# One fused attention and mixture-of-experts kernel: first q and k pieces, shorter masks, the flag moved to GpSimd, and identity turns on TensorE at the start

## The chip, the cores and the metric

The kernel runs on one core of a Trainium2 chip. The metric is the device time of one execution in microseconds (us), as the median of several runs. An execution has a profile: one run of the program taken by the hardware profiler, with a start and a duration for each instruction of each engine and for each DMA packet. The engines are TensorE (PE in the rows, PEld its weight loads), VectorE (DVE), ScalarE (ACT), GpSimd (POOL) and SyncE (SP). A "q" behind a name (SPq, ACTq, DVEq) is that engine's sequencer.

## What is computed

Three layers, one behind the other. The first is attention with a window of keys and some sink keys:

```python
scores = scale * np.matmul(q, k.transpose(0, 1, 3, 2))      # 4 x 8 heads, 768 x 768
is_sink = pos[None, :] < int(n_sink)
rel = pos[:, None] - pos[None, :]
in_window = (rel >= 0) & (rel < int(window))
scores = np.where(is_sink | in_window, scores, -1000000000.0)
...
attn = np.matmul(softmax(scores), v)                        # rows: (4*768, 512)
```

The second is a routed layer: each of the 3072 rows goes to the expert with the largest logit of `x @ w_gate + modality_bias[modality_id]`, of 8 experts, and becomes `gate * (relu(x @ w1[e]) @ w2[e])`. The third is `relu`-like: `h = max(x @ w1, x @ w2, x @ w3)`, then `h @ w_out`. `n_sink` (4) and `window` (128) are inputs, so the kernel reads them on the chip.

## The kernel before

*Tiling.* The 32 heads are 16 pairs; a pair's 768 queries are 6 tiles of 128 (`QT`). A unit `n` is one tile of one pair, and a batch `k` is two units; there are 96 units and 48 batches (`NB`). A unit needs only its own and the previous tile of keys and 8 sink columns, so its window of scores is 128, 256 or 264 columns wide (`win_of`), and the masks of three windows serve all units. After the attention come the routing, the first expert's tiles, a loop over the other experts' tiles, and the third layer. Only the attention's beginning is touched here.

*Five instruction streams.* Each engine has its own block, and semaphores order them; a `wait_ge` at the head of an engine's queue holds everything behind it. `step(...)` is an instruction that is waited for before the next one.

*SP* (line 320 on) loads q, k and v of pairs 0 and 1 in order, and then a pair whenever `qk_free` and `values_done` say that a buffer is free.

*ScalarE* first issues the DMA of the limits (`limits_i`, L924), does one `Exp`, waits for `to_rows_cleared` and issues the gate weights (L933, into `to_rows`), the modality bias and ids. Then it waits for `near_ready`, reads the flag `near` and branches.

*GpSimd* makes the identity, the key and query positions (`key_at`, `query_at`, counted in `windows_made`), `own_block`, clears `to_rows`, and makes other constants (`consts_made`). Later it spreads sinks and scatters rows.

*VectorE* computes for each window `rel = query - key` and `kept = rel >= 0` (`causal`, L1165 and L1166). When the limits are there it casts them (L1353) and makes `bounds` of them: column 0 is `n_sink`, column 1 `window`. Five steps make `near_i`, the flag that the limits fit the narrow windows (L1361 to L1365). `make_mask(t)` (L1170 to L1172) makes a window's mask; `mask(k)` adds the mask to a batch's scores out of PSUM and takes the row minimum (L1182). Order: `causal` of all three, bounds, flag, `make_mask(0)`, `make_mask(1)`, `mask(0)`, branch on the flag, `make_mask(2)`, `mask(1)`, `mask(2)`, then the loop over batches.

*TensorE* does `scores(0)`, waits for `near_ready`, branches, and then `scores(1)` (behind `masked_ready` 4, since its two units use banks 0 to 3 as `scores(0)` does), `turn_probs(0)`, `scores(2)`; it waits for the gate weights (`gate_w_loaded`) and `consts_made`, and enters the loop: `turn_probs(k+1)`, `to_row(k-1)`, `sinks(k)`, `scores(k+3)`, `values(k)`. `turn_probs` (L583) transposes the exponentials by a product with the identity, into banks 4 and 7. In the loop's first round `turn_probs(1)` waits until ScalarE has copied the turned tiles of batch 0 (`pT_kept`).

*ScalarE in the loop*: `exps(0)`, `exps(1)`, `keep_pT(0)`, then for each batch `exps(k+2)` (L907) and `keep_pT(k+1)` (L916). `exps` of a unit needs its `masked_ready`, and `mask` of a unit needs the `exp_done` of the unit two before it.

Of the kernel before, what the change touches and what calls it, by code (L numbers as in the profile page):

```python
# [12 lines left out]
P = 128  # L13


SK = 8


def build_program(nc, q_t, k_t, v_p, v_s, limits_in, mod_t, dims, w_gate, modality_bias, w1, w2,
# [44 lines left out]
    with ctx:  # L64
        def sem(name):
            return ctx.enter_context(nc.semaphore(name))
# [177 lines left out]
        qk_free = sem("qk_free")  # L244
# [61 lines left out]

        def key_tiles(t):
            return (t,) if t == 0 else (t - 1, t)
# [11 lines left out]
        def _(sp):  # L320
# [8 lines left out]
            for g in range(2):  # L329
                load_qk(g)  # L330
                load_v(g)
# [65 lines left out]
        def _(pool):  # L397
# [23 lines left out]
            for i in range(4):  # L421
# [5 lines left out]
                                    base=SROWS - 1, pattern=[[SROWS, P // SROWS]], channel_multiplier=-1))  # L427

# [130 lines left out]
        def _(pe):  # L559
            def scores(k):  # L560
                if k >= 2:
                    pe.wait_ge(masked_ready, 4 * (k - 1) + 4)
                for n in (2 * k, 2 * k + 1):
                    g, t = divmod(n, QT)
                    if t == 0:
                        pe.wait_ge(qk_loaded[g % 2], 32 * (g // 2) + 32)
                    for hd in range(2):
                        rows = slice(D * hd, D * hd + D)
                        pe.matmul(bank[2 * (n % 2) + hd][:, 0:win_of(t)], qT[g % 2][rows, t * P:(t + 1) * P],  # L569
                                  kT[g % 2][rows, win_at(t):win_at(t) + win_of(t)], start=True, stop=True  # L570
                                  ).then_inc(scores_ready, 1)
# [61 lines left out]

            pe.wait_ge(ident_made, 1)
            scores(0)
            pe.wait_ge(near_ready, 1)
# [185 lines left out]
            with pe.If(near > 0):  # L822
                pe.wait_ge(masked_ready, 4)
                scores(1)
                turn_probs(0)
                scores(2)
                pe.wait_ge(gate_w_loaded, 32)
                pe.wait_ge(consts_made, 1)
                for k in range(NB):
                    b, c = divmod(k, BPB)  # L830
                    if k + 1 < NB:
                        turn_probs(k + 1)
                    if b and c == RANK + 1:
                        pe.wait_ge(ranks_read, b)
                    if k:
                        to_row(k - 1)
                    sinks(k)
                    if k + 3 < NB:
                        scores(k + 3)
                    if b and c == RANK:  # L840

                        pe.wait_ge(rows_kept, 2 * k + 1)
                        ranks(b - 1)
                    values(k)
                tail(NB - 1)
# [50 lines left out]
        def _(act):  # L896
# [34 lines left out]
            act.wait_ge(to_rows_cleared, 1)  # L931
            for hd in range(2):
                act.dma_start(to_rows[D * hd:D * hd + D, :, 2 * D + E * hd:2 * D + E * hd + E],  # L933
                              w_gate.rearrange("(a b d) e -> b d a e", b=2, d=D)[hd, :, :, :]).then_inc(gate_w_loaded, 16)
            act.dma_start(bias_in[:, :, :], modality_bias.rearrange("(o m) e -> o m e", o=1)
                           .broadcast_to([P, 2, E])).then_inc(consts_loaded, 16)
            act.dma_start(mod_i[:, :, :].rearrange("p t w -> p (t w)"), mod_t.bitcast(I32)).then_inc(consts_loaded, 16)
# [210 lines left out]
        def _(dve):  # L1148
# [13 lines left out]
            def causal(t):  # L1162
                n = win_of(t)
                dve.wait_ge(windows_made, t + 1)
                step(dve.tensor_scalar(rel[:, t, 0:n], key_at[:, t, 0:n], -1.0, query_at[:, t:t + 1], ALU.mult, ALU.add))  # L1165
                step(dve.tensor_scalar(kept[:, t, 0:n], rel[:, t, 0:n], 0.0, None, ALU.is_ge))  # L1166

            def make_mask(t):
                n = win_of(t)
                step(dve.scalar_tensor_tensor(kept[:, t, 0:n], rel[:, t, 0:n], bounds[:, 1:2], kept[:, t, 0:n], ALU.is_lt, ALU.mult))  # L1170
                step(dve.scalar_tensor_tensor(kept[:, t, 0:n], key_at[:, t, 0:n], bounds[:, 0:1], kept[:, t, 0:n], ALU.is_lt, ALU.max))
                step(dve.tensor_scalar(masks[:, t, 0:n], kept[:, t, 0:n], -NEG, NEG, ALU.mult, ALU.add))  # L1172

            def mask(k):

                for n in (2 * k, 2 * k + 1):
# [3 lines left out]
                    for hd in range(2):  # L1180
                        dve.wait_ge(scores_ready, 2 * n + hd + 1)
                        dve.tensor_tensor_reduce(  # L1182
                            out=masked[n % 2][:, hd, 0:win_of(t)], in0=bank[2 * (n % 2) + hd][:, 0:win_of(t)],
# [176 lines left out]

            step(dve.tensor_scalar(fits[:, 0:1], bounds[:, 0:1], float(SK), None, ALU.is_le))  # L1361
            step(dve.tensor_scalar(fits[:, 1:2], bounds[:, 1:2], float(P + 1), None, ALU.is_le))
            step(dve.tensor_scalar(fits[:, 2:3], bounds[:, 1:2], 1.0, None, ALU.is_ge))
            step(dve.tensor_reduce(fits[:, 0:1], fits[:, :], AX.X, ALU.min))
            dve.tensor_copy(near_i[:, :], fits[:, 0:1]).then_inc(near_ready, 1)  # L1365
# [399 lines left out]
```

## Time and profile before

| | us |
|---|---|
| median of 3 runs (947.0 to 948.47) | 948.44 |
| the profiled execution's own time | 946.36 |
| its span, first to last instruction | 944.7 |

| engine | busy us | share of the span |
|---|---|---|
| TensorE (matmul) | 916.1 | 97% |
| VectorE | 384.1 | 41% |
| ScalarE | 309.9 | 33% |
| GpSimd | 136.8 | 14% |

The attention takes about the first 200 us of the span. A chain of waits follows the last instruction back to what released it, step by step; a timeline lists instructions in order of time, with the idle time before one and what ended it in brackets; a table by stretch gives busy times and the granted TensorE clock (1.00 is 2.4 GHz, 0.50 is 1.2 GHz).

### The profile page before, as it was taken

The numbers are of one execution on the slowest core, as the hardware profiler recorded it, in microseconds if no ns is written. First come the engines' busy times: TensorE is split into PE (matmuls) and PEld (weight loads), VectorE is DVE, ScalarE is ACT, GpSimd is POOL, SyncE is SP. The second block draws the span as 40 slices with busy tenths as digits, with TensorE's granted clock in tenths as the row PEclk, the third lists the DMA queues.
The fourth block names the chain that finished last, engine by engine and source line by source line (L and its number), as shares of the span: only waits on it lengthen the run. The fifth ranks groups of instructions, "written<-read, shape, count | busy, mean of one in ns | idle before, by whom it ended". The sixth has DMA issues, their size and how long they took to land.

```text
span 944.7 us, 15327 instructions
## 1 busy us (share of the span) xinstructions
PE 916.1 (97%) x5140; PEld 747.4 (79%) x5140; DVE 384.1 (41%) x1176; ACT 309.9 (33%) x759; POOL 136.8 (14%) x228
## 2 busy tenths in 40 slices
PE   5999999989999999999999899999999999999996
PEld 3787878755888888888888688888888888888885
DVE  6778787857422226322225743023122122121220
ACT  5777777745111115111113612112112112112111
POOL 3111322232222222220001000100100001001001
PEclk9999999999999999999999999999999999999999
DMA  4455744276411114511111300101101000000001
GB/s 144 156 187 179 244 131 154 97 251 242 154 56 45 39 40 133 178 45 44 44 44 46 115 1 15 75 1 50 40 0 56 33 0 22 23 1 34 12 1 47
DMA packets 31230, 75.06 MB, mean 79 GB/s; under 512 B 4880, under 2 KB 6976, under 8 KB 31168
## 3 DMA queue, kind: packets, MB, share of 16 engines
q1 hardware_dynamic: 20624, 46.41, 15.0%
q0 software_dynamic: 8992, 26.80, 8.1%
q10 hardware_dynamic: 1552, 1.10, 0.4%
q8 instruction: 31, 0.51, 0.2%
q14 instruction: 31, 0.25, 0.1%
HBM read 52.77 MB, written 21.52 MB: 79 GB/s over the span
## 4 chain that ended last, share of the span: by engine, by line
PE 93%; DVE 3%; DMA 1%; issue 1%; POOL 1%; ACT 0%; DVEq 0%; POOLq 0%
PE bank L649 23%; PE bank L647 23%; PE bank L648 23%; PE bank L569 5%; PE bank L616 4%; PE bank L583 4%; PE bank L591 2%; PE bank L676 2%; PE bank L713 1%; PE bank L604 1%; PE bank L642 1%; PE bank L704 1%; PE bank L772 1%; DMA x_sorted<-x_rows,pos 1%; DVE masked L1182 1%
## 5 line engine op out<-in xcount | busy, mean ns | idle before, releaser
L649 PE MATMUL bank<-yT_hi,m_lo 128*128 128x512 f32 x432 | 168.7, 391 | 0.0
L647 PE MATMUL bank<-yT_hi,m_hi_b 128*128 128x512 f32 x288 | 112.0, 389 | 0.0
L648 PE MATMUL bank<-yT_lo,m_hi_b 128*128 128x512 f32 x288 | 112.0, 389 | 0.0
L1591 DVE TENSOR_TENSOR b_sb<-bank,a_sb 128x512 f32<-128x512 f32 x36 | 24.9, 691 | 193.0 <-PE bank L649 193.0
L649 PEld LDWEIGHTS bank<-yT_hi,m_lo 128*128 128x128 f32 x432 | 81.5, 189 | 17.0
L1079 ACT ACTIVATE gT_hi<-g_sb 128x512 fp32r<-128x512 f32 x36 | 22.8, 632 | 199.9 <-DVE g_sb L1594 199.9
L551 POOL DMA_INDIRECT out<-o_sb,marks_by_row x24 | 23.3, 972 | 384.4 <-ACT o_sb L1094 329.7
L647 PE MATMUL bank<-w_hi,xT_hi 128*128 128x512 f32 x192 | 76.2, 397 | 0.0
L647 PE MATMUL bank<-w_hi,hT_hi 128*128 128x512 f32 x192 | 75.9, 396 | 0.0
L649 PE MATMUL bank<-w_hi,xT_lo 128*128 128x512 f32 x192 | 74.9, 390 | 0.0
L649 PE MATMUL bank<-w_hi,hT_lo 128*128 128x512 f32 x192 | 74.9, 390 | 0.0
L648 PE MATMUL bank<-w_lo,xT_hi 128*128 128x512 f32 x192 | 74.8, 390 | 0.0
L648 PE MATMUL bank<-w_lo,hT_hi 128*128 128x512 f32 x192 | 74.8, 389 | 0.0
L1182 DVE CUSTOM_DVE_ANT_0 masked<-bank,masks 128x264 f32<-128x264 f32 (+1 forms) x192 | 67.0, 404 | 15.9 <-PE bank L569 15.6
L569 PE MATMUL bank<-kT,qT 64*128 64x264 f32 (+2 forms) x384 | 53.8, 400 | 10.6 <-DMA kT<-in_k_t 7.2
L648 PEld LDWEIGHTS bank<-yT_lo,m_hi_b 128*128 128x128 f32 x288 | 54.1, 188 | 11.3
L647 PEld LDWEIGHTS bank<-yT_hi,m_hi_b 128*128 128x128 f32 x288 | 54.1, 188 | 11.2
L647 PE MATMUL bank<-yT_hi,m_hi_a 128*128 128x512 f32 x144 | 56.7, 394 | 2.0 <-DVE yT_lo L1573 2.0
L648 PE MATMUL bank<-yT_lo,m_hi_a 128*128 128x512 f32 x144 | 56.7, 394 | 0.0
L647 PE MATMUL bank<-mo_hi,gT_hi 128*128 128x512 f32 x144 | 56.5, 392 | 0.0
L907 ACT ACTIVATE probs_a<-masked,row_min 128x264 f32<-128x264 f32 (+2 forms) x96 | 46.3, 484 | 29.6 <-DVE row_min L1182 29.4
L649 PE MATMUL bank<-mo_hi,gT_lo 128*128 128x512 f32 x144 | 56.1, 389 | 0.0
(227 smaller groups left out, 1577.4 us busy)
## 6 DMA issues: line engine op xcount, KB each, us to landing
w_sb<-in_moe_w SPq DMA_DIRECT2D x5, 2048.0 KB, 10.4
xr<-x_sorted POOLq DMA_DIRECT2D x28, 256.0 KB
y_dense<-y POOLq DMA_DIRECT2D x26, 256.0 KB, 2.3
kT<-in_k_t SPq DMA_DIRECT2D x16, 400.0 KB, 6.8
qT<-in_q_t SPq DMA_DIRECT2D x16, 384.0 KB, 5.7
v_in<-in_v_p SPq DMA_DIRECT2D x16, 384.0 KB, 2.9
yr<-y_dense SPq DMA_DIRECT2D x6, 1024.0 KB, 6.5
m_sb<-in_moe_w SPq DMA_DIRECT2D x6, 768.0 KB
```

The costliest lines, as they stand in the source:

```text
L551: pool.indirect_dma_start(out=out[:, :], out_offset=bass.IndirectOffsetOnAxis(ap=marks_by_row[:, g * GT + t, 1:2], axis=0), in_=o_sb[:, t, ...
L569: pe.matmul(bank[2 * (n % 2) + hd][:, 0:win_of(t)], qT[g % 2][rows, t * P:(t + 1) * P], kT[g % 2][rows, win_at(t):win_at(t) + win_of(t)], ...
L583: mm = pe.transpose(bank[(4, 7)[n % 2]][:, col:col + P], probs[n % 4][:, hd, at:at + P], ident[:, :])
L591: pe.matmul(bank[5][:, u * PW:(u + 1) * PW], oT[:, u * P:(u + 1) * P], to_rows[:, k // BPP % PPB, :], start=True, stop=True).then_inc(rows ...
L616: mm = pe.matmul(bank[6][D * hd:D * hd + D, n % 2 * P:n % 2 * P + P], v_in[g % 2][:, tile, D * hd:D * hd + D], pT[n % 4][:, col:col + P], ...
L647: pe.matmul(psum, a_hi, b_hi, start=first, stop=False)
L648: pe.matmul(psum, a_hi, b_lo, start=False, stop=False)
L649: return pe.matmul(psum, a_lo, b_hi, start=False, stop=last)
L907: last = act.activation(probs[n % 4][:, hd, 0:win_of(t)], masked[n % 2][:, hd, 0:win_of(t)], ACT.Exp, bias=row_min[:, n % 2, hd:hd + 1], s ...
L1079: act.activation(gT_hi[:, f, :], g_sb[:, f % 2, :], ACT.Copy).then_inc(gT_hi_made, 1)
L1182: dve.tensor_tensor_reduce(out=masked[n % 2][:, hd, 0:win_of(t)], in0=bank[2 * (n % 2) + hd][:, 0:win_of(t)], in1=masks[:, min(t, 2), 0:wi ...
L1591: dve.tensor_tensor(b_sb[:, f % 2, :], bank[b0 + 1][:, :], a_sb[:, f % 2, :], ALU.max).then_inc(b_kept, 1)
```

## The change

- SP loads the first 256 columns of q and k of pair 0 in transfers of their own (`qk_first`), then the rest. It also issues the gate weights, bias and ids, which ScalarE issued, behind a wait for `to_rows_cleared`.
- GpSimd computes the flag, in six instructions, behind a wait for `bounds_made` and ahead of clearing `to_rows`. VectorE's five steps for it go.
- `causal`'s second step makes `rel` the larger of itself and -1.0e6 times itself, so one comparison with the window covers both sides, and `make_mask` has two steps instead of three.
- Units 2 and 3 put their scores into banks 4, 7, 5 and 6, so `scores(1)` waits for no mask. TensorE does `scores(1)` ahead of the flag and `scores(2)` ahead of `turn_probs(0)`, which waits for all masks of batch 1.
- TensorE transposes the identity 14 times ahead of `scores(0)`, 12 times ahead of `scores(1)` and 8 times ahead of `turn_probs(0)` (`keep_warm`); nothing reads the results.

```diff
+        def score_bank(n, hd):
+            return (4, 7, 5, 6)[2 * n - 4 + hd] if n in (2, 3) else 2 * (n % 2) + hd
@@ block.sync
-            for g in range(2):
-                load_qk(g)
-                load_v(g)
+            FIRST = 2 * P
+            sp.dma_start(qT[0][:, 0:FIRST], q_t[0, :, 0:FIRST]).then_inc(qk_first, 16)
+            sp.dma_start(kT[0][:, 0:FIRST], k_t[0, :, 0:FIRST]).then_inc(qk_first, 16)
+            sp.dma_start(qT[0][:, FIRST:S], q_t[0, :, FIRST:S]).then_inc(qk_loaded[0], 16)
+            sp.dma_start(kT[0][:, FIRST:KW], k_t[0, :, FIRST:KW]).then_inc(qk_loaded[0], 16)
+            load_v(0)
+            load_qk(1)
+            load_v(1)
+            sp.wait_ge(to_rows_cleared, 1)
+            for hd in range(2):
+                sp.dma_start(to_rows[...], w_gate...).then_inc(gate_w_loaded, 16)
+            sp.dma_start(bias_in[:, :, :], modality_bias...).then_inc(consts_loaded, 16)
+            sp.dma_start(mod_i[...], mod_t...).then_inc(consts_loaded, 16)
@@ block.gpsimd, behind own_block and ahead of the memset of to_rows
+            pool.wait_ge(bounds_made, 1)
+            pool.tensor_scalar(fits[:, 0:1], bounds[:, 0:1], float(SK), None, ALU.is_le)
+            pool.tensor_scalar(fits[:, 1:2], bounds[:, 1:2], float(P + 1), None, ALU.is_le)
+            step(pool.tensor_scalar(fits[:, 2:3], bounds[:, 1:2], 1.0, None, ALU.is_ge))
+            step(pool.tensor_tensor(fits[:, 0:1], fits[:, 0:1], fits[:, 1:2], ALU.mult))
+            step(pool.tensor_tensor(fits[:, 0:1], fits[:, 0:1], fits[:, 2:3], ALU.mult))
+            pool.tensor_copy(near_i[:, :], fits[:, 0:1]).then_inc(near_ready, 1)
@@ block.tensor
             def scores(k):
                 if k >= 2:
-                    pe.wait_ge(masked_ready, 4 * (k - 1) + 4)
+                    pe.wait_ge(masked_ready, 4 if k == 2 else 4 * k)
                 for n in (2 * k, 2 * k + 1):
                     g, t = divmod(n, QT)
-                    if t == 0:
+                    if n == 0:
+                        pe.wait_ge(qk_first, 32)
+                    if n == 2 or t == 0 and g:
                         pe.wait_ge(qk_loaded[g % 2], 32 * (g // 2) + 32)
...
+            def keep_warm(count, at):
+                for _ in range(count):
+                    pe.transpose(bank[at][:, 3 * P:4 * P], ident[:, :], ident[:, :])
             pe.wait_ge(ident_made, 1)
+            keep_warm(14, 6)
             scores(0)
+            keep_warm(12, 6)
+            scores(1)
             pe.wait_ge(near_ready, 1)
...
             with pe.If(near > 0):
-                pe.wait_ge(masked_ready, 4)
-                scores(1)
+                scores(2)
+                pe.wait_ge(masked_ready, 6)
+                keep_warm(8, 4)
+                pe.wait_ge(masked_ready, 8)
                 turn_probs(0)
-                scores(2)
                 pe.wait_ge(gate_w_loaded, 32)
@@ block.scalar
-            act.wait_ge(to_rows_cleared, 1)
-            (the four act.dma_start of gate weights, bias and ids)
@@ block.vector
             def causal(t):
...
-                step(dve.tensor_scalar(kept[:, t, 0:n], rel[:, t, 0:n], 0.0, None, ALU.is_ge))
+                step(dve.scalar_tensor_tensor(rel[:, t, 0:n], rel[:, t, 0:n], -1.0e6, rel[:, t, 0:n], ALU.mult, ALU.max))
             def make_mask(t):
                 n = win_of(t)
-                step(dve.scalar_tensor_tensor(kept..., rel..., bounds[:, 1:2], kept..., ALU.is_lt, ALU.mult))
-                step(dve.scalar_tensor_tensor(kept..., key_at..., bounds[:, 0:1], kept..., ALU.is_lt, ALU.max))
-                step(dve.tensor_scalar(masks[:, t, 0:n], kept[:, t, 0:n], -NEG, NEG, ALU.mult, ALU.add))
+                step(dve.tensor_scalar(kept..., rel..., bounds[:, 1:2], NEG, ALU.is_ge, ALU.mult))
+                step(dve.scalar_tensor_tensor(masks..., key_at..., bounds[:, 0:1], kept..., ALU.is_ge, ALU.mult))
...
             step(dve.tensor_tensor(bounds[:, :], bounds[:, :], bounds_hi[:, :], ALU.add))
-            (the five steps of fits and near_i)
+            dve.sem_inc(bounds_made, 1)
             make_mask(0)
             make_mask(1)
```

## Rows read from the trace of the kernel before

**Rows 1.** The page, part 4: the chain's shares of the span by engine.
```profile
PE 93%; DVE 3%; DMA 1%; issue 1%; POOL 1%; ACT 0%; DVEq 0%; POOLq 0%
```

**Rows 2.** The chain of waits, 0 to 30 us: start us, us, what.
```profile
1.03 4.82 DMA limits_i<-in_limits
...
5.95 0.98 DVE limits L1353
...
7.56 0.17 DVE bounds L1359
...
8.51 0.15 DVE near_i L1365
...
12.22 2.13 PE bank L569 x8
14.35 1.47 PE bank L583 x6
```

**Rows 3.** Timeline, 8 to 18 us: start us, us, engine line, operation, [idle before <-releaser].
```profile
10.97 0.29 DVE L1182 CUSTOM_DVE_ANT_0 masked<-bank,masks 128x128 f32<-128x128 f32 x1
...
12.23 0.49 DVE L1170 SCALAR_TENSOR_TENSOR kept<-rel,bounds,kept 128x264 f32<-128x264 f32 x1
...
13.64 0.43 DVE L1182 CUSTOM_DVE_ANT_0 masked<-bank,masks 128x264 f32<-128x264 f32 x1
...
14.47 0.52 ACT L907 ACTIVATE probs_b<-masked,row_min 128x264 f32<-128x264 f32 x1 [1.09 <-DVE row_min L1182]
...
17.58 1.07 PE L583 MATMUL bank<-ident,probs_b 128*128 128x128 f32 x8 [0.55 <-ACT pT_a L916]
```

**Rows 4.** Mask lines, 0 to 20 us: ns min/median/max, first and last start.
```profile
L1165 DVE TENSOR_SCALAR rel<-key_at,query_at x3: 286/357/430, 2.1 to 3.6; 128x128 f32<-128x128 f32 x1, 128x256 f32<-128x256 f32 x1, 128x264 f32<-128x264 f32 x1
...
L1171 DVE SCALAR_TENSOR_TENSOR kept<-key_at,bounds,kept x3: 352/484/494, 9.0 to 12.8; 128x128 f32<-128x128 f32 x1, 128x256 f32<-128x256 f32 x1, 128x264 f32<-128x264 f32 x1
```

**Rows 5.** GpSimd's groups by form and timeline, 0 to 30 us.
```profile
L454 POOL TENSOR_TENSOR sink_cols<-sinkT,own_block 128x128 f32<-128x128 f32 x4 | 1.6, 399 | 11.7 <-DVE sinkT L1192 11.5
...
4.38 0.58 POOL L429 MEMSET to_rows<- 128x576 f32 x1
...
8.55 0.15 POOL L447 IOTA marks<- 128x24 int32 x1 [0.17 <-POOL tile_no L445]
```

**Rows 6.** Gate weights in the timeline; two DMA issue rows, KB, us to landing.
```profile
5.04 1.40 ACTq L933 DMA_DIRECT2D to_rows<-in_moe_w_gate  x2
...
to_rows<-in_moe_w_gate ACTq DMA_DIRECT2D x2, 8.0 KB, 6.4
...
v_sink<-in_v_s SPq DMA_DIRECT2D x16, 64.0 KB, 2.9
```

**Rows 7.** DMA queues, 3.0 to 3.5 us: packets, MB, share of 16 engines.
```profile
q1 hardware_dynamic: 28, 0.09, 49.2%
q10 hardware_dynamic: 28, 0.00, 2.6%
```

**Rows 8.** DMA queues, 5.5 to 6.0 us.
```profile
q1 hardware_dynamic: 56, 0.18, 88.7%
```

**Rows 9.** Table by stretch, 11 to 12 us: last columns PEclk, DMA share, GB/s.
```profile
11.00:12.00 1.00, 0.00 (x0) 0.00 (x0) 1.00 (x7) 0.49 (x3) 0.00 (x0) 1.00 0.04 6
```

**Rows 10.** Timeline of GpSimd and VectorE; L1198's ns min/median/max.
```profile
6.69 0.20 POOL L437 MEMSET ones<- 128x128 f32 x1
...
184.85 1.00 POOL L462 DMA_INDIRECT x_sorted<-x_rows,pos  x1 [2.52 <-DVE pos L1302]
...
185.44 0.38 DVE L1198 TENSOR_SCALAR sum_eps<-row_sum 128x4 f32<-128x4 f32 x1
...
L1198 DVE TENSOR_SCALAR sum_eps<-row_sum x48: 125/128/380, 18.1 to 194.7; 128x4 f32<-128x4 f32 x48
```

**Rows 11.** Timeline of TensorE at 530 us; a stretch with granted clock.
```profile
530.61 1.96 PE L772 MATMUL bank<-ident,yr 128*128 128x128 f32 x16 [1.59 <-issue]
...
534.80:538.20 3.40, 3.40 (x9) 2.61 (x9) 3.40 (x7) 3.40 (x8) 0.00 (x0) 0.51 0.79 270
```

More of the change, by code:

```diff
@@ L243, in build_program @@
         qk_loaded = [sem(f"qk_loaded{i}") for i in range(2)]
-        qk_free = sem("qk_free")
+        qk_free, qk_first = sem("qk_free"), sem("qk_first")
+        bounds_made = sem("bounds_made")
         v_loaded = [sem(f"v_loaded{i}") for i in range(2)]
@@ L327, in load_v @@
                 sp.dma_start(v_sink[g % 2][:, :], v_s[g, :, :]).then_inc(v_loaded[g % 2], 16)
-            for g in range(2):
-                load_qk(g)
-                load_v(g)
+            FIRST = 2 * P
[8 more added lines that the diff above has]
+            for hd in range(2):
+                sp.dma_start(to_rows[D * hd:D * hd + D, :, 2 * D + E * hd:2 * D + E * hd + E],
+                             w_gate.rearrange("(a b d) e -> b d a e", b=2, d=D)[hd, :, :, :]).then_inc(gate_w_loaded, 16)
+            sp.dma_start(bias_in[:, :, :], modality_bias.rearrange("(o m) e -> o m e", o=1)
+                          .broadcast_to([P, 2, E])).then_inc(consts_loaded, 16)
+            sp.dma_start(mod_i[:, :, :].rearrange("p t w -> p (t w)"), mod_t.bitcast(I32)).then_inc(consts_loaded, 16)
             def rows(w):
@@ L568, in scores @@
                         rows = slice(D * hd, D * hd + D)
-                        pe.matmul(bank[2 * (n % 2) + hd][:, 0:win_of(t)], qT[g % 2][rows, t * P:(t + 1) * P],
+                        pe.matmul(bank[score_bank(n, hd)][:, 0:win_of(t)], qT[g % 2][rows, t * P:(t + 1) * P],
                                   kT[g % 2][rows, win_at(t):win_at(t) + win_of(t)], start=True, stop=True
@@ L930, in _ @@
             act.sem_inc(o_free, 1)
-            act.wait_ge(to_rows_cleared, 1)
[L932 to L937, printed above, removed]
             act.wait_ge(near_ready, 1)
@@ L1165, in causal, with mask @@
                 step(dve.tensor_scalar(rel[:, t, 0:n], key_at[:, t, 0:n], -1.0, query_at[:, t:t + 1], ALU.mult, ALU.add))
-                step(dve.tensor_scalar(kept[:, t, 0:n], rel[:, t, 0:n], 0.0, None, ALU.is_ge))
+                step(dve.scalar_tensor_tensor(rel[:, t, 0:n], rel[:, t, 0:n], -1.0e6, rel[:, t, 0:n], ALU.mult, ALU.max))
             def make_mask(t):
                 n = win_of(t)
-                step(dve.scalar_tensor_tensor(kept[:, t, 0:n], rel[:, t, 0:n], bounds[:, 1:2], kept[:, t, 0:n], ALU.is_lt, ALU.mult))
-                step(dve.scalar_tensor_tensor(kept[:, t, 0:n], key_at[:, t, 0:n], bounds[:, 0:1], kept[:, t, 0:n], ALU.is_lt, ALU.max))
-                step(dve.tensor_scalar(masks[:, t, 0:n], kept[:, t, 0:n], -NEG, NEG, ALU.mult, ALU.add))
-            def mask(k):
-                for n in (2 * k, 2 * k + 1):
+                step(dve.tensor_scalar(kept[:, t, 0:n], rel[:, t, 0:n], bounds[:, 1:2], NEG, ALU.is_ge, ALU.mult))
+                step(dve.scalar_tensor_tensor(masks[:, t, 0:n], key_at[:, t, 0:n], bounds[:, 0:1], kept[:, t, 0:n], ALU.is_ge, ALU.mult))
+            def mask(k, units=2):
+                for n in (2 * k, 2 * k + 1)[-units:]:
                     t = n % QT
@@ L1182, in mask @@
                         dve.tensor_tensor_reduce(
-                            out=masked[n % 2][:, hd, 0:win_of(t)], in0=bank[2 * (n % 2) + hd][:, 0:win_of(t)],
+                            out=masked[n % 2][:, hd, 0:win_of(t)], in0=bank[score_bank(n, hd)][:, 0:win_of(t)],
                             in1=masks[:, min(t, 2), 0:win_of(t)], scale=-SCALE, scalar=3.0e38, op0=ALU.add, op1=ALU.min,
@@ L1359, in _ @@
             step(dve.tensor_tensor(bounds[:, :], bounds[:, :], bounds_hi[:, :], ALU.add))
[L1361 to L1365, printed above, removed]
+            dve.sem_inc(bounds_made, 1)
             make_mask(0)
```

## The prediction, made before the result was known

> **What bounds the kernel now.** I read the chain of waits first, over the whole span: TensorE carries 93% of it [rows 1]. Nothing in the change removes a multiply of the later stages, so the only time it can give back lies where TensorE is not yet the chain. That is the beginning. The chain of the first 20 us [rows 2] starts with the DMA of the four limit words (lands at 5.85), goes through VectorE's cast (0.98), the bounds (ready at 7.73), the five steps of the flag (8.66) and the masks, and then alternates between engines. The timeline of the same stretch [rows 3] gives the milestones of before: first masking of scores at 10.97, masks for the third window from 12.23, `mask(1)` at 13.64, `exps(1)` at 14.47, and the second batch of turns, `turn_probs(1)`, at 17.58, which waits for ScalarE's copy of the first. The reader should see that every step up to 17.58 hangs on the one before. From there on queues are full and everything downstream is started by events (`qk_free`, `values_done`, `star_ready`), none by a clock: a shift of `turn_probs(1)` should be a shift of the end.
>
> **The change part by part.** All starts are against before's trace.
>
> *Masks and flag on VectorE.* `causal` keeps two instructions per window and stays ahead of the limits (its last window starts at 3.6 [rows 4]; with 0.36 and a dearer second step of 0.49 it is over before 5). Behind the bounds the five flag steps leave: 8.66 - 7.73 = 0.93. `make_mask` falls from three instructions to two: a tensor_scalar with a pointer operand, priced by L1165 (0.29, 0.36 to 0.43), and a scalar_tensor_tensor by L1171 (0.35, 0.48, 0.49) [rows 4], with 0.03 between steps; the new `sem_inc` I put at 0.1 (between 0 and one small step, 0.15 [rows 2]). So `mask(0)` starts at 7.73 + 0.1 + (0.29 + 0.35) + (0.36 + 0.48) + 4 x 0.03 = 9.43, 1.54 earlier. `mask(0)` with the branch took 12.23 - 10.97 = 1.26, so the third mask starts at 10.69, takes 0.40 + 0.49 + 0.06, and `mask(1)` starts at 11.64: **2.0 earlier** [rows 3]. `exps(1)`, the copy and `turn_probs(1)` follow by the same 2.0, to 15.58, if nothing else becomes late.
>
> *The limits' DMA.* In the slice 3.0 to 3.5 the two queues moved 28 packets each, one of SP's for one of ScalarE's [rows 7]; when the limits were through, SP's queue alone moved 56 in such a slice [rows 8]. So a limits packet and the 3 KB row it alternates with took twice the time of a row alone: 16 x 0.5 / 56 = 0.14 for the row, 0.29 for the pair, and 128 packets over 16 engines are 8 pairs. The first pieces of q and k have rows of 1 KB, a third; if the row's part falls in proportion, 8 x 0.095 = 0.76 is saved. The packet times in this stretch are uneven, so I take 0.6, with ends 0 and 0.9.
>
> *The cast.* It took 0.98 at 5.95 where another cast took 0.15 [rows 2], and it ended at 6.93, just behind GpSimd's memset of `ones` at 6.89 [rows 10], where GpSimd paused. The same coincidence stands at 185.44: a VectorE step of 0.13 median took 0.38 and ended within 0.03 of GpSimd's 184.85 + 1.00 [rows 10]. In the new order GpSimd is parked at `bounds_made` then, so I take 0.6 off, ends 0 and 0.83. The reverse is a cost: GpSimd's flag, `to_rows` and constants now run beside `make_mask`. Nearest rows for that: 0.25 lost per hit (0.38 against 0.13), 0.83 for the cast. I take +0.3, ends 0 and +1.5. The Trainium skill's GPSIMD Engine Reference, Key points, says the engine shares its SBUF interfaces with VectorE and names two-port modes and two-input instructions as what contends. By that rule 0.83 would leave the cast and the scalar_tensor_tensor steps would be the ones to pay; the sum would be 0.2 lower and its contention end the more likely. The trace agrees with it at the two steps above; it doesn't show it on `make_mask`, which ran when GpSimd was done.
>
> *The flag on GpSimd.* Six instructions on one or two columns. No such row exists; bounds are an iota of 24 columns, 0.15, and a 128-column tensor_tensor, 0.40 [rows 5], with three step returns that I estimate at 0.07 each: 1.1 to 2.6, taken as 1.5 (nearer the iota, whose size is nearer). Ready at 7.73 + 0.1 + 1.5 = 9.3; VectorE asks at 10.69, ScalarE at 9.43 + 0.5, TensorE behind `scores(1)`. Cost nothing; at the upper end about 0.6 on ScalarE, which then still starts `exps(1)` in time.
>
> *What is queued behind it.* GpSimd's wait holds `to_rows` (memset of 0.58) and all constants behind it: `to_rows` cleared at 10.0, and the rest, which before ran from the memset's end at 4.96 to 8.70 [rows 5], ends at 13.8. TensorE asks for `consts_made` at 15.58: free, with 1.8 of cover. SP now waits for `to_rows_cleared` and issues the gate weights: 0.7 each [rows 6], so the second is issued from 10.7. Landing costs 2.9 on a quiet queue (v_sink) and 6.4 in before's crowded one [rows 6]: 13.6 or 17.1, against 15.58. Before, SP's backlog and these small loads were through soon after 11 [rows 9], so I take the quiet price. The later pairs of q and k wait for `qk_free`, which comes later than SP is done. ScalarE's four issues go; it was waiting anyway.
>
> *TensorE.* First pieces, two banks more and 26 identity turns bring `scores(1)` and `scores(2)` ahead of `turn_probs(0)`. Before, 8 score instructions took 2.13 at 12.22 and 6 turns 1.47 (0.245 each), while 8 turns at 17.58 took 1.07 (0.134) [rows 2, 3]: half speed, then full. The wait for the scores of `mask(2)` thus leaves the chain. Eight turns at 0.134 are 1.07 from the third unit's masking (11.64 + 0.7), then six are 0.8: over at 14.2, before ScalarE ends `exps(1)` at 14.5. Nothing, if the clock is full.
>
> **Sum:** -2.0 - 0.6 - 0.6 + 0.3 = **-2.9 us**; ends -3.7 and -0.5. The profiled execution took 946.36 (span 944.7 and 1.66 around it), so it would take 943.5. The median of the runs shown is 948.44, 2.1 above it; the same difference gives **945.5**.
>
> **The rivals.**
> *Gate weights late.* SP's two small loads price like before's: landed at 17.1, and TensorE stands at `gate_w_loaded`. The bounds' earlier 0.9 still shift it, so 1.4 is left: 947.1. For it: 6.4 is what these very loads took. Against: SP's backlog is over when they start.
> *The clock stays at half speed.* At 0.245 the 40 turns up to the end of `turn_probs(0)` are 9.8, the three scores 1.6 (by its columns, 0.73 of the others') + 2.1 + 2.1: 15.6 of queue, begun at about 2.0 (the identity is made ahead of VectorE's first step at 2.1 [rows 4]), over at 17.6 against 15.82 before. Of these 1.8 about 1.0 is hidden, since before ScalarE came to the copy only behind `exps(1)`, at 14.47 + 4 x 0.52: 0.8 later, 949.2. If it falls only after `scores(1)`, the eight and six turns take 3.4 and 1.2 is left of the gain: 947.2. For it: 16 turns from 530.61, behind 1.59 of idle time, were followed by a granted clock of 0.51, the 1.2 GHz level, from 534.8 [rows 11]. Against: the rise before 17.58 came behind 2.13 of scores and 1.47 of turns without a gap [rows 2, 3]. The chance is 0.13, since turns were a large part of that work. The Trainium skill's TensorE: Matmul & The Clock Gate, Part 4, states that the full clock doesn't engage for transposes, which aren't counted as work in the same way; by that rule the 26 turns at the beginning would warm nothing and this rival would be the forecast, at 949.2. The rise before 17.58 neither proves nor excludes it.
> *The flag is dear on GpSimd* (the slower side). Every engine's branch, and the gate weights, wait for it. With p for one instruction, `turn_probs(1)` starts at 7.8 + 6p + 0.2 + 0.7 + 0.7 + 2.9 + 0.2; it is late from p = 0.85 and costs 2.1 at p = 1.2: 950.5. For it only GpSimd's 1.00 for a descriptor step [rows 10]; against it [rows 5].
> *Nothing arrives*: a later stage swallows the shift, 948.4. The chain shows no wait on anything fixed in time.
>
> **How the numbers follow.** Forecast 0.66, late gate weights 0.10, clock 0.13, dear flag 0.04, nothing 0.07. About 0.2% (1.9 us) is what a measurement of this kernel can tell from no change. The forecast alone spans 944.7 to 947.9; with the runs' own spread of 0.7 at the low end, 944.0. The high end goes to 948.4 to take in late gate weights, the mild clock case and the nothing case. Most but not all of the forecast lies beyond 1.9 (0.85 of it, 0.56), and 0.02 of the others: faster 0.58, same 0.36, slower 0.06.
>
> **What would show it.** Right: the cast shorter and earlier, `mask(0)` starting below 9, `exps(1)` below 12.5, `turn_probs(1)` below 15.6 with its wait on ScalarE's copy, and the same distance from there to the end. Wrong: `turn_probs(1)` waiting for `to_rows`; turns of 0.21 or more at `turn_probs(0)`; VectorE's masks beginning after GpSimd's flag; `make_mask` steps stretched beside GpSimd.

## The result, and the profile after

The changed kernel takes 942.1 us as the median of 5 runs (940.47 to 942.65), the kernel before, run beside it, 947.0 (946.07 to 948.47): a ratio of 0.994, 95% interval 0.9924 to 0.9956. So it is faster, by 4.9 us, where 2.9 was forecast. The profiled execution of after took 940.47 (span 938.6) against 946.36 (944.7). Executions of either kernel differ by some 1.7 us according to whether the granted clock falls to half once in a later stage, so shifts are read below at points of the beginning, above all at `turn_probs(1)`, at `turn_probs(2)` and at the first x turn, the first product of the second layer.

First VectorE in the timeline of after, 3.9 to 11 us (start, duration, engine line, operation), then ScalarE and TensorE of the same stretch and the first x turn of after and of before:

```profile
3.97 0.43 DVE L1196 SCALAR_TENSOR_TENSOR rel<-rel 128x264 f32<-128x264 f32 x1
4.45 0.17 DVE L1382 CAST limits<-limits_i 128x4 f32<-128x4 int32 x1
...
5.26 0.16 DVE L1388 TENSOR_TENSOR bounds<-bounds,bounds_hi 128x2 f32<-128x2 f32 x1
...
7.19 0.29 DVE L1211 CUSTOM_DVE_ANT_0 masked<-bank,masks 128x128 f32<-128x128 f32 x1
...
9.44 0.43 DVE L1211 CUSTOM_DVE_ANT_0 masked<-bank,masks 128x264 f32<-128x264 f32 x1
```

```profile
8.34 0.40 ACT L944 ACTIVATE probs_a<-masked,row_min 128x128 f32<-128x128 f32 x1 [5.37 <-DVE row_min L1211]
...
10.28 0.52 ACT L944 ACTIVATE probs_b<-masked,row_min 128x264 f32<-128x264 f32 x1
```

```profile
1.80 3.25 PE L664 MATMUL bank<-ident 128*128 128x128 f32 x14 [1.80 <-POOL ident L423]
4.98 1.65 PE L596 MATMUL bank<-kT,qT 64*128 64x128 f32 x8
6.57 1.53 PE L664 MATMUL bank<-ident 128*128 128x128 f32 x12
...
10.29 1.09 PE L664 MATMUL bank<-ident 128*128 128x128 f32 x8 [0.21 <-DVE row_min L1211]
11.22 0.82 PE L610 MATMUL bank<-ident,probs_a 128*128 128x128 f32 x6
13.39 1.06 PE L610 MATMUL bank<-ident,probs_b 128*128 128x128 f32 x8 [1.35 <-ACT pT_a L953]
...
16.14 1.09 PE L610 MATMUL bank<-ident,probs_a 128*128 128x128 f32 x8
...
197.64 0.65 PE L677 MATMUL bank<-ident,xr 128*128 128x128 f32 x4 [1.54 <-DMA xr<-x_sorted]
```

```profile
202.07 0.66 PE L642 MATMUL bank<-ident,xr 128*128 128x128 f32 x4 [1.88 <-DMA xr<-x_sorted]
```

The same points side by side; the cast, the first masking, `mask(1)`, `exps(1)` and `turn_probs(1)` of before are in [rows 2, 3]:

| us | before | after | moved |
|---|---|---|---|
| cast of the limits starts | 5.95 | 4.45 | -1.50 |
| bounds ready | 7.73 | 5.42 | -2.31 |
| `mask(0)` | 10.97 | 7.19 | -3.78 |
| `mask(1)` | 13.64 | 9.44 | -4.20 |
| `exps(1)` | 14.47 | 10.28 | -4.19 |
| `turn_probs(1)` | 17.58 | 13.39 | -4.19 |
| `turn_probs(2)` | 20.67 | 16.14 | -4.53 |
| first x turn | 202.07 | 197.64 | -4.43 |

In after the cast no longer waits for the limits. They landed 3.3 us after their issue at 1.02, and the cast follows the last step of `causal` (3.97 + 0.43 = 4.40). With the first rows at 1 KB the limits landed 3.0 to 3.3 after issue in nine executions of this document, and in the eight of them that have the change's `causal` the cast started at 4.44 or 4.45. So an earlier landing would bring nothing more here.

What the beginning gained, the rest of the attention kept: from `turn_probs(1)` to the first x turn are 184.5 before and 184.25 after. From the first x turn to the end of the span are 742.6 before and 741.0 after. That last 1.7 is not of the change; the stretch in which before ran at half the granted clock [rows 11] ran at full clock in after's profile (below: busy times by engine, then the clock, DMA share, GB/s). Variants of either kernel below have 741.0 to 741.6 without that fall and 742.6 to 742.8 with it.

```profile
534.80:538.20 3.40, 3.40 (x17) 2.81 (x16) 3.40 (x7) 3.31 (x3) 0.00 (x0) 1.00 0.57 220
```

GpSimd and the gate weights in after: the flag's first and last step, the memset behind it, SP's issue, and landing (KB, us from issue):

```profile
5.67 0.27 POOL L447 TENSOR_SCALAR fits<-bounds 128x1 f32<-128x1 f32 x1 [1.21 <-DVEq L1389]
...
7.27 0.18 POOL L452 CAST near_i<-fits 128x1 int32<-128x1 f32 x1
7.39 0.57 POOL L454 MEMSET to_rows<- 128x576 f32 x1
```

```profile
8.04 1.40 SPq L344 DMA_DIRECT2D to_rows<-in_moe_w_gate  x2
...
to_rows<-in_moe_w_gate SPq DMA_DIRECT2D x2, 8.0 KB, 2.7
```

The second of the two is issued at about 8.7 and landed by 11.5, 1.9 ahead of `turn_probs(1)`, which waits for ScalarE's copy `pT_a`, as before.

### The profile page after: what moved, and what is told of

It is laid out like the page before. It is cut to its first block, busy times and chain, and to the rows that moved or that the text cites. A ratio compares the mean times of both kernels' runs of the same rounds, so it can differ in the third digit from the quotient of the medians.

```text
span 938.6 us, 15397 instructions
## 1 busy us (share of the span) xinstructions
PE 918.2 (98%) x5174; PEld 750.3 (80%) x5174; DVE 382.1 (41%) x1168; ACT 309.9 (33%) x759; POOL 138.2 (15%) x234
## 4 chain that ended last, share of the span: by engine, by line
PE 93%; DVE 3%; issue 1%; DMA 1%; POOL 1%; ACT 0%; DVEq 0%; POOLq 0%
PE bank L682 23%; PE bank L684 23%; PE bank L683 23%; PE bank L596 4%; PE bank L643 4%; PE bank L610 4%; PE bank L618 3%; PE bank L711 2%; PE bank L748 1%; PE bank L631 1%; PE bank L677 1%; PE bank L739 1%; PE bank L807 1%; DVE masked L1211 1%; DMA x_sorted<-x_rows,pos 1%
## 5 line engine op out<-in xcount | busy, mean ns | idle before, releaser
L683 PE MATMUL bank<-mo_lo,gT_hi 128*128 128x512 f32 x144 | 56.0, 389 | 0.0
L1056 ACT ACTIVATE xT_hi<-bank 128x512 fp32r<-128x512 f32 x25 | 15.3, 613 | 121.7 <-PE bank L677 121.7
```

What stands on the lines that cost most here:

```text
L683: pe.matmul(psum, a_hi, b_lo, start=False, stop=False)
```

## The experiments

Under test is the prediction's sum: the limits' landing, the cast and the shorter masks each shift the chain, and TensorE costs nothing while its clock is full. Rivals are named with each. All but the last run are a single execution each. In the traces without a fall of the clock on the way, the time from `turn_probs(2)` to the first x turn lies between 181.1 and 182.4, so a shift of the first x turn is read together with the earlier points.

### The landing of the limits

*Pair 0 loaded whole*, with all else of the change kept:

```diff
-            (first 256 columns of q and k on qk_first, the rest on qk_loaded[0])
+            load_qk(0)
...
-                    if n == 0:
-                        pe.wait_ge(qk_first, 32)
-                    if n == 2 or t == 0 and g:
+                    if t == 0:
```

> The changed kernel with q and k of pair 0 loaded whole again (rows of 3 KB), TensorE waiting for the whole of both. Theory A, the limits land late because each of their packets alternates with a long row: limits land at about 5.85 instead of 4.35, the cast starts at 5.95, and the second batch of turns (13.39 in the changed kernel) starts near 14.9. Theory B, the earlier landing has another cause (the small loads taken off ScalarE's queue, for one): limits at 4.35 and the second turns within 0.2 of 13.4.

*First pieces of 512 columns*: `FIRST = 4 * P` in place of `2 * P`, so rows of 2 KB in place of 1 KB.

> The changed kernel with first pieces of 512 columns (rows of 2 KB) instead of 256. If the length of the rows sets the limits' landing, it falls between 4.35 and 5.85, near 5.1, and the second turns start near 14.1. If it is the splitting itself that helps (shorter transfers, more of them), the landing stays at 4.35 and the second turns at 13.4.

The row of the limits' DMA in after and with whole loads (KB, us from issue to landing):

```profile
limits_i<-in_limits ACTq DMA_DIRECT2D x1, 2.0 KB, 3.3
```

```profile
limits_i<-in_limits ACTq DMA_DIRECT2D x1, 2.0 KB, 5.3
```

All are issued at 1.02 to 1.04. The landing grows with the rows that SP's queue carries beside it: 1 KB 3.0 to 3.3, 2 KB (the 512 columns) 3.9, 3 KB 4.8 to 5.3 (4.8 in the kernel before [rows 2], 5.3 here). So the first pieces are the cause, not some other part of the change. That it is the length of their rows and not their size, which grows with it, rests on the packets of the two queues, 28 for 28 in before [rows 7]; no run separates the two. `turn_probs(1)` came at 13.97 with 512 columns. With whole loads the cast started at 6.41 and `turn_probs(1)` at 16.24, both later than I had put them, the second also because q and k were late there too and the clock fell (below).

*The split alone*, on the kernel before (SP's loads and `qk_first` as in the change, nothing else):

> The kernel before, with only the first 256 columns of q and k of pair 0 loaded as pieces of their own. Theory A: limits land near 4.35, the cast starts near 4.45, masking starts 1.5 earlier than 10.97 (9.5), and up to 0.8 earlier still (8.7) if the cast meets a pause of GpSimd; the second turns start at 15.3 to 16.1 instead of 17.58. Theory B: limits at 5.85, masking at 10.97, second turns at 17.58.

The limits landed 3.2 after issue and the cast took 0.17 at 4.31. But `turn_probs(1)`, at 16.38, came later than the 15.3 to 16.1 that I had put, and the first x turn is at 200.90, only 1.17 earlier than before. Two VectorE steps beside two GpSimd steps show where the rest of it went (starts and durations):

```profile
4.51 0.51 DVE L1363 TENSOR_SCALAR bounds<-limits 128x2 f32<-128x2 f32 x1
...
7.48 0.89 DVE L1179 TENSOR_SCALAR masks<-kept 128x128 f32<-128x128 f32 x1
```

```profile
4.38 0.61 POOL L434 MEMSET to_rows<- 128x576 f32 x1
...
7.52 0.77 POOL L449 IOTA all_keys<- 128x768 f32 x1
```

The tensor_scalar of two columns, 0.17 when alone, ended at 5.02 with the memset (4.99); the one of 128 columns, 0.23 in before, ended at 8.37 with the iota (8.29). The scalar_tensor_tensor steps between them took 0.34 and 0.45.

### GpSimd beside VectorE

*Before, with GpSimd held until the cast is over:*

```diff
+            pool.wait_ge(cast_done, 1)
             step(pool.memset(to_rows[:, :, :], 0.0))
...
             step(dve.tensor_copy(limits[:, :], limits_i[:, :]))
+            dve.sem_inc(cast_done, 1)
```

> The kernel before, with GpSimd waiting for the end of VectorE's cast of the limits before it clears its tile for the gate weights; nothing else. If GpSimd's work is what stretches the cast, it takes 0.17 instead of 0.97 at 5.95, masking starts at 10.2 instead of 10.97 and the second turns at 16.8 instead of 17.58. If the cast is long for another reason (first step after VectorE's idle time, data just landed), it stays at 0.97 and nothing else moves by more than 0.1.

```profile
6.13 0.17 DVE L1354 CAST limits<-limits_i 128x4 f32<-128x4 int32 x1 [1.85 <-DMA limits_i<-in_limits]
6.44 0.64 DVE L1358 TENSOR_SCALAR bounds<-limits 128x2 f32<-128x2 f32 x1
...
9.54 0.88 DVE L1173 TENSOR_SCALAR masks<-kept 128x128 f32<-128x128 f32 x1
```

```profile
6.48 0.58 POOL L430 MEMSET to_rows<- 128x576 f32 x1 [2.16 <-DVEq L1355]
...
9.57 0.77 POOL L445 IOTA all_keys<- 128x768 f32 x1
```

The cast fell from 0.97 to 0.17, so GpSimd was its cause. But the work that GpSimd then released met the next steps: 0.64 beside the memset, 0.88 beside the iota. `mask(0)` came at 11.82 and `turn_probs(1)` at 18.43, both 0.85 later than in before (0.18 of that is a later landing of the limits), and the first x turn at 203.48, 1.4 later. So the contention that the forecast feared is real; it moved.

*One iota put ahead of GpSimd's wait, in the changed kernel* (the line of `all_keys`, moved up to stand just ahead of `pool.wait_ge(bounds_made, 1)`):

> The changed kernel with one GpSimd instruction, the iota of 768 columns (0.77 us), moved ahead of GpSimd's wait for the bounds, so that it starts at about 4.38, just ahead of VectorE's cast of the limits at 4.45. Theory A (a one-input VectorE instruction - cast, tensor_scalar - that meets a GpSimd memset or iota is held until that one ends; in the kernel before with only the loads split, a tensor_scalar of 0.29 took 0.89 at 7.48 and ended with the iota of 7.52 to 8.29): the cast takes 0.65 to 0.75 instead of 0.17 and ends at 5.1 to 5.2 with the iota; the bounds, mask(0) and turn_probs(1) are 0.5 to 0.6 later (mask(0) at 7.7, turn_probs(1) at 13.9 to 14.0). Rival B (the cast was long in the kernel before for another reason, as a queue or the data's arrival): cast 0.17, nothing moves by over 0.1. Rival C (each VectorE step beside GpSimd is stretched a little): cast about 0.3 and the two tensor_scalar behind it 0.2 to 0.3 each.

```profile
4.44 0.17 DVE L1382 CAST limits<-limits_i 128x4 f32<-128x4 int32 x1
4.65 0.68 DVE L1385 TENSOR_SCALAR bounds<-limits 128x2 f32<-128x2 f32 x1
```

```profile
4.53 0.77 POOL L446 IOTA all_keys<- 128x768 f32 x1
```

The iota started 0.15 later than I had put it, so the cast escaped and the step behind it was hit: 0.68 instead of 0.17, over at 5.33 with the iota (5.30). `mask(0)` came at 7.68 (+0.49), `turn_probs(1)` at 13.88 (+0.49) and the first x turn at 198.20 (+0.56). One GpSimd instruction, on a tile that VectorE doesn't use then, costs the whole kernel half a microsecond.

*Four affine selects instead of the iota:*

```diff
+            for i in range(4):
+                pool.affine_select(out=zeros[:, i * P:(i + 1) * P], in_=ident[:, :], compare_op=ALU.not_equal, ...)
             pool.wait_ge(bounds_made, 1)
```

> The changed kernel with four GpSimd affine selects of 128 columns, which read and write, put ahead of GpSimd's wait for the bounds (into a buffer that is cleared later): about 1.02 to 1.36 us from 4.38 on, beside the cast and the bounds. Theory A (only GpSimd's memsets and iotas hold a one-input VectorE step; beside affine selects in the changed kernel a tensor_scalar of 264 columns took 0.39, no longer than alone): the cast takes 0.17 to 0.25, the four small steps behind it 0.16 to 0.27 each (as 0.27 and 0.21 in the kernel before with only the loads split), mask(0) starts within 0.3 of 7.19; the flag, on GpSimd, is later by 0 to 0.4. Rival B (any GpSimd instruction of that size holds it): cast 0.9 to 1.3 with its end at the end of the selects, mask(0) at 8.0 to 8.3 and turn_probs(1) later by the same.

```profile
4.65 0.27 DVE L1388 TENSOR_SCALAR bounds<-limits 128x2 f32<-128x2 f32 x1
```

```profile
4.60 1.03 POOL L447 TENSOR_SCALAR_AFFINE_SELECT zeros<-ident 128x128 f32<-128x128 f32 x4
```

The steps lose 0.04 to 0.10 each, `mask(0)` 0.21, the first x turn 0.08. Selects of 0.26 each hold a step for less than one of their own length; the memsets and iotas above held a tensor_scalar to their end in all five meetings. Not every iota does: `causal`'s tensor_scalar of 128 columns took its 0.29 at 2.08 in before and after, beside iotas of 128 columns from 2.01 to 2.24 and from 2.20 to 2.51. The Trainium skill's SBUF — State Buffer, Who interferes with whom, says that cast and tensor_scalar can take a port pair that is shared with GpSimd, and that the second to issue then blocks until the first is done. The rows above agree (0.17 to 0.68, over with the iota); that the cast of before was held beyond one instruction, from 5.95 to 6.92, over the end of four affine selects (to 6.20) and three memsets (the last [rows 10], to 6.89), is more than that sentence says.

### TensorE: the identity turns and its clock

*The change without the 34 turns:*

```diff
-            keep_warm(14, 6)
             scores(0)
-            keep_warm(12, 6)
...
-                keep_warm(8, 4)
```

> The changed kernel without its 34 identity turns; all else stays. Theory A (the turns raise TensorE's clock, and the order of waits makes that worth little): the scores of batch 0 start when q and k have landed, near 4.6 us, and run at half speed, the clock rises some 3 to 4 us later on the real products, and mask(0) starts at 7.2 as before, since it waits for VectorE's own masks; scores(1) and (2) at half speed would take 4.1 instead of 2.05, over by about 10.5, and turn_probs(0) 1.5 instead of 0.82. Then the second turns, turn_probs(1), come at 13.4 to 13.7 (0 to 0.3 later), because ScalarE is busy without a gap from 8.3 to 13.1 anyway. Rival B (the turns carry part of the gain): turn_probs(1) at 14.2 or later. Rival C, a clock rule by which transposes don't count as work: every milestone from scores(0) on is equal within 0.1 and the granted clock rises no later than with the turns (6.5 us).

```profile
13.53 1.94 PE L610 MATMUL bank<-ident,probs_b 128*128 128x128 f32 x8 [0.88 <-ACT pT_a L950]
...
18.46 1.60 PE L610 MATMUL bank<-ident,probs_a 128*128 128x128 f32 x8
...
200.90 0.66 PE L675 MATMUL bank<-ident,xr 128*128 128x128 f32 x4 [1.98 <-DMA xr<-x_sorted]
```

`turn_probs(1)` came 0.14 later, as I had written. I had not looked further: its 8 turns took 1.94 instead of 1.06, the scores behind it 1.66 instead of 0.93, the values 1.55 instead of 0.88, and `turn_probs(2)` is 2.3 later, the first x turn 3.26 later. Nor did the clock rise on the real products as soon as I had put it: at 17, in the values, they still ran at half speed. At 200.90 the kernel stands where the split alone had put it. Without the turns, the other parts of the change bring nothing past that.

*Without the last eight alone* (and the wait for six masks ahead of them):

> The changed kernel without the last eight identity turns (the wait that came with them goes too); the 26 ahead stay. Theory A (they bridge a gap: without them TensorE stands from about 10.1 to 11.2 and the clock falls back or, if that gap is too short for it, stays): either turn_probs(0) runs at 0.136 us a turn and all stands within 0.1, or the clock falls in the waits behind it and the first x turn is 0.8 us or more later. Rival B (they only cost TensorE time): turn_probs(0) up to 0.2 earlier, nothing later. I take 'within 0.2 at the first x turn' as the likelier, since the clock had risen at 6.5 and products run until 10.1.

```profile
12.00:14.00 2.00, 0.64 (x3) 0.67 (x4) 1.61 (x11) 2.00 (x8) 0.22 (x2) 0.59 0.00 0
14.00:16.00 2.00, 2.00 (x13) 1.67 (x13) 0.41 (x3) 2.00 (x8) 0.61 (x2) 0.50 0.01 4
16.00:18.00 2.00, 2.00 (x18) 1.31 (x14) 1.29 (x8) 1.10 (x6) 0.00 (x0) 0.50 0.00 0
18.00:20.00 2.00, 2.00 (x15) 1.71 (x12) 0.86 (x5) 1.54 (x6) 0.76 (x2) 0.71 0.74 222
```

I had taken "within 0.2" as the likelier; it was wrong. In this table by stretch the granted clock (third from the end) falls from 1.00 to 0.59 and 0.50 behind a wait of 1.43 us ahead of `turn_probs(0)` and one of 1.41 ahead of `turn_probs(1)`, and stays there until after 18. `turn_probs(2)` came at 18.30 instead of 16.14. The first x turn, at 202.45, holds a second fall of the clock (0.83 from 200 to 210) and isn't compared. So eight turns that cost 1.09 us of TensorE time in a gap keep 2.2 us. This is one execution, but in the seven traces that keep the eight turns and load pair 0 in pieces (after among them) the granted clock is 1.00 from 8 to 20.

*44 turns instead of 14 ahead of the first scores:*

> 44 instead of 14 identity turns ahead of the first scores. Theory A (transposes alone raise the granted clock, as in the kernel with pair 0 loaded whole, where it rose at 4.9 us behind 14 turns and nothing else): the turns start at 1.8 at a pitch of 0.213 us and go to 0.128 somewhere between 4.9 and 6.6 us; all 44 are over by 8.5 to 9.0, the first scores take 0.9 to 1.0, mask(0) starts at 9.0 to 9.5 and turn_probs(1) 1.5 to 2.3 later than 13.4. Rival B (transposes don't count): 44 x 0.213 = 9.4, the turns are over at 11.2 and the first scores take 1.6 at half speed, mask(0) starts at 11.6 or later, turn_probs(1) at 17 or later, and the granted clock rises only behind the scores.

```profile
1.81 7.58 PE L664 MATMUL bank<-ident 128*128 128x128 f32 x44 [1.81 <-POOL ident L423]
9.31 0.93 PE L596 MATMUL bank<-kT,qT 64*128 64x128 f32 x8
```

At 0.213 from one start to the next, as in the first 14, 44 would take 9.4; they took 7.58 (0.4 to 0.9 longer than I had put it, as the clock rose later, and `turn_probs(1)`, at 16.45, is 3.1 later, where I had put 1.5 to 2.3), and the scores behind them ran at full speed, 0.93. Turns alone raise the clock. When they do so varies: behind the same 14 turns the same first scores took 1.65 in after, 1.16 without the last eight turns and 0.93 with the affine selects. With pair 0 loaded whole it shows too: the first scores, behind 14 turns and 2.47 us of waiting, took 0.93, and then the clock fell, 0.50 from 8.4 to 11.6 (no product ran in the wait, so these rows don't show when it had risen):

```profile
7.52 0.93 PE L590 MATMUL bank<-kT,qT 64*128 64x128 f32 x8 [2.47 <-DMA kT<-in_k_t]
```

```profile
8.40:11.60 3.20, 3.20 (x16) 2.87 (x16) 2.75 (x12) 1.29 (x7) 2.74 (x10) 0.50 0.70 271
```

The Trainium skill's TensorE: Matmul & The Clock Gate, Part 4, states that transposes don't bring the full clock; the measurement differs (0.93 behind turns alone, against 1.65 in before, where nothing stood ahead of the scores), and it decides.

*The turns alone, on the kernel before* (14 ahead of `scores(0)`, 12 behind it, 8 ahead of `turn_probs(0)`):

> The kernel before with the 34 identity turns alone (14 ahead of the first scores, 12 behind them, 8 ahead of turn_probs(0)). In the changed kernel, taking the turns out made the first x turn 3.3 us later (200.9 instead of 197.6). Theory A (the turns are worth that only where the rest of the beginning is short, since a gap lets the clock fall back): TensorE has nothing between about 11 us and the scores of batch 1 at 12.2, the clock's second rise is then about where it was (16.0), and the eight turns cost as much as they bring; first x turn between 201.4 and 202.4 (0.7 earlier to 0.3 later). Rival B (the turns' gain stands by itself): first x turn at 198.5 to 200, and the other parts of the change would then be worth only the rest.

```profile
8.29 2.16 PE L636 MATMUL bank<-ident 128*128 128x128 f32 x12
12.23 2.13 PE L569 MATMUL bank<-kT,qT 64*128 64x264 f32 x8 [1.78 <-DVE row_min L1189]
14.29 1.84 PE L636 MATMUL bank<-ident 128*128 128x128 f32 x8
```

```profile
8.80:14.40 5.60, 3.82 (x19) 2.55 (x18) 5.20 (x21) 1.86 (x8) 0.00 (x0) 0.52 0.42 134
```

The first x turn came at 202.91, 0.84 later than in before and outside what I had expected. As with whole loads, TensorE waited (here 2.37 us) for q and k ahead of the first scores; these took 0.93, and the clock fell within the 12 turns behind them, which took 2.16 instead of 1.53. It was still down when, after 1.78 us of waiting for VectorE, the scores of batch 1 ran (2.13, as in [rows 2]), and the eight turns cost 1.84. So the turns alone cost 0.84 at the first x turn, the other parts without the turns bring 1.17, and both together 4.43. The turns with the split alone, which takes the wait for q and k away, were not run.

### Two smaller parts

*The third batch's scores put back behind `turn_probs(0)`:*

> The changed kernel with the third batch's scores put back behind turn_probs(0); the banks stay. Theory A (the order itself is worth a few tenths, as ScalarE is busy until 13.1 us anyway): turn_probs(1) at 13.4 as with the change, mask(2) starts at about 12.5 instead of 11.41, exps(2) 0.1 to 0.5 later than 13.03, turn_probs(2) 16.2 to 16.6 instead of 16.14 and the first x turn of the second layer 0.1 to 0.5 later than 197.6. Rival B (with 1.0 us of products less ahead of the eight turns the clock falls back): turns of turn_probs(0) at 0.2 or more, and the first x turn over 1 us later.

`turn_probs(1)` stays (13.37). `mask(2)` starts at 12.81 instead of 11.41, `exps(2)` at 13.64 instead of 13.03, `turn_probs(2)` (16.76) is 0.62 later, and the first x turn, at 198.53, 0.89 later; the order is worth more than the 0.5 that I had allowed.

*The first unit masked ahead of the second window's mask:*

```diff
             make_mask(0)
+            mask(0, (0,))
             make_mask(1)
-            mask(0)
+            mask(0, (1,))
```

> The changed kernel with the first unit's scores masked right behind its own window's mask, ahead of the mask of the second window. ScalarE is busy without a gap from its first exponential at 8.34 to 13.1, so what starts it earlier should arrive. Theory A: first masking at 6.3 to 6.8 instead of 7.19, ScalarE's first exponential, which then waits for the flag (ready at 7.45), at 7.9 to 8.1; turn_probs(1) at 13.0 to 13.2 instead of 13.39 and the first x turn 0.2 to 0.4 earlier than 197.6; the time 941.2 to 942.4 as a median, too little to tell from the changed kernel's. Rival B (the flag on GpSimd is what is late next): first exponential at 8.3, nothing moves.

First masking came at 6.27, but ScalarE's first exponential at 8.50, later than 8.34, and `turn_probs(1)` at 13.55. The flag's last step in GpSimd's timeline took 0.45 there, instead of 0.18, and VectorE's third mask stood behind the flag:

```profile
7.16 0.45 POOL L452 CAST near_i<-fits 128x1 int32<-128x1 f32 x1
```

```profile
8.65 0.40 DVE L1200 TENSOR_SCALAR kept<-rel,bounds 128x264 f32<-128x264 f32 x1 [0.27 <-issue]
```

So what was late next was the flag, as the rival said: ready at 7.61 instead of 7.45, with ScalarE's first exponential 0.89 and VectorE's third mask 1.04 behind it, as in after (8.34 and 8.49). The first x turn came 0.26 earlier (197.38), no more than such traces differ by, and the time is 941.06 as a median of 4 (940.04 to 941.87; ratio to before 0.9935, interval 0.9911 to 0.9959), which can't be told from the changed kernel's 942.1.

## Why the prediction was wrong, step by step

*What was right.* The chain from the limits through the masks bounds the beginning (from the cast on; `causal` has taken the landing's place ahead of it), and `turn_probs(1)` follows it. From the bounds to `mask(0)` the forecast saved 1.54 and 1.47 was measured; to `mask(1)` 2.0 and 1.89. `exps(1)` and `turn_probs(1)` followed to 0.01. The six flag steps took 1.78 where 1.5 was put, the gate weights landed at the quiet price (2.7 against 2.9) with 1.9 us of cover (2.0 forecast), so neither rival came. That the flag cost nothing was luck, though: the prediction gave it 1.4 us of cover at VectorE (9.3 to 10.69) and left out the time from the flag to the first work behind it, 1.04 there and 0.89 on ScalarE. In after VectorE ended `mask(0)` at 8.38 and went on at 8.49, a gap of 0.11 against 0.07 in before, so there was no cover left. The way to the first x turn stayed, within 0.25.

*What failed: the size of the limits' term.* It was put at -0.6 with ends 0 and 0.9, and measured -1.50 at the cast. The direction (longer rows beside them slow the limits) was right, as the landing times for 1, 2 and 3 KB show. The error was to price a pair of packets from one slice [rows 7], with the row's part at 0.14 from a slice in which it ran alone [rows 8], so that only two thirds of that could ever be saved. ScalarE's queue carries the limits alone here; its packets in half a microsecond, before, 2.5 to 3.0 and 4.0 to 4.5 (queue, packets, MB, share of 16 engines):

```profile
q10 hardware_dynamic: 12, 0.00, 1.1%
...
q10 hardware_dynamic: 25, 0.00, 2.2%
```

and after, 2.0 to 2.5 and 2.5 to 3.0:

```profile
q10 hardware_dynamic: 15, 0.00, 1.6%
...
q10 hardware_dynamic: 61, 0.00, 6.3%
```

In before the 144 packets of ScalarE's queue take the six slices from 2.5 to 5.5, a mean of 24 per slice, not 28; in after they take four, from 2.0 to 4.0, a mean of 36, with 61 in the best, and they begin a slice earlier, which no price per pair has in it. Read over all slices, the term would have been a pair of 16 x 0.5 / 24 = 0.33 us; scaled to a third as its rows are, 0.11. That is 0.22 for each of 8 or 9 pairs, 1.8 to 2.0, and would have bounded the 1.50 from above.

*The cast* was put at -0.6 (ends 0 and 0.83) and gave -0.80: held by GpSimd, as said, and freed whole. *The contention* was put at +0.3 and is 0 in after: the `make_mask` steps took 0.29 to 0.49, as priced. It is not that there is none (0.3 to 0.7 for one or two steps in each of three experiments); GpSimd was busy with the flag's steps of one column then, and its memsets and iotas ran beside VectorE's masking of scores out of PSUM, whose steps kept their 0.29 and 0.43.

*TensorE* was put at nothing, "if the clock is full". That held. But the condition is worth 3.3 us, more than the whole sum, and the text has it only as a rival, at 949.2 or 947.2. The turns make it: without them the same kernel took 943.73, and 3.26 is lost at the first x turn. Only 0.14 of that shows at `turn_probs(1)`, so the prediction's "a shift of `turn_probs(1)` should be a shift of the end" holds only between kernels with the same clock behind it. The rise that the rival doubted is shown by the 44 turns, which sped up among themselves, with 0.93 for the scores behind them. The order of the scores, put at nothing too, is worth 0.6 to 0.9 by the experiment; at `turn_probs(2)` 0.34 of it stands beyond the forecast's chain.

*The sum of the misses.* At `turn_probs(1)`: limits -0.90, cast -0.20, contention -0.30, masks +0.11, together -1.29, from -2.90 to -4.19. Of the 3.4 between 945.5 and 942.1 that is 1.3; 0.24 came behind `turn_probs(1)`; 1.44 is the kernel before itself, whose median was 948.44 in the three runs shown and 947.0 in the five beside after, which is the luck of those runs and no step of the sum (counted from 947.0 the range would have begun at 942.6, and 942.1 lies below that too); and 0.4 is left, less than the spread of either set of runs. Whether a later fall of the clock comes less often in the changed kernel than in before isn't settled.

## What to carry to other kernels

Price a shared DMA stretch over all its slices, not by one, and keep a small transfer that everything waits for beside short rows. A VectorE cast or tensor_scalar on the critical chain should have no long GpSimd memset or iota beside it; holding GpSimd back only helps if what it then releases meets other kinds of steps. And where a forecast says "nothing, if the clock is full", find what keeps it full, and price the stretch without it: here that cover was worth three of the four microseconds.

## What the hardware showed that was not expected

- Two waits of 1.4 us each ahead of turns, at 9.7 and 12 us, came before the granted clock's fall to 0.50, where it was still at 16 to 18, behind products without a gap from 13.4 on; with eight identity turns in the first of the two it stayed at 1.00.
- The clock column shows 1.00 for the stretch at the very start, where products run at half speed (14 turns took 3.25, and 12 later ones 1.53); only a later fall shows in it. In the run without turns it is 1.00 throughout, though the values at 17 took 1.55 instead of 0.88. At the start the durations of the products have to be read.
- Masking steps that read PSUM kept their 0.29 and 0.43 beside GpSimd's memset, affine selects and iota, while a tensor_scalar of two columns in SBUF took 0.51 to 0.68 instead of 0.17.
